# Attention: the last tile's output over the whole array, and the last q and k rows transposed first

### What is the reference?

```python
def _attn_ref(q, k, v, s):
    scale = 1.0 / np.sqrt(D)
    scores = scale * np.matmul(q, k.transpose(0, 1, 3, 2))
    causal = np.triu(np.ones((S, S), dtype=bool), k=1)
    cum = np.cumsum(np.maximum(s, 0.0), axis=-1)
    bias = -(cum[:, :, :, None] - cum[:, :, None, :])
    scores = np.where(causal, -1000000000.0, scores + np.minimum(bias, 0.0))
    scores = scores - np.max(scores, axis=-1, keepdims=True)
    attn = np.exp(scores)
    attn = attn / (np.sum(attn, axis=-1, keepdims=True) + 1e-09)
    return np.matmul(attn, v)

def reference(**kwargs):
    x = _attn_ref(q, k, v, s)              # then (B, S, H * D)
    x = _moe_ref(x=x, **moe_kwargs)
    return _moe2_ref(x=x, **moe2_kwargs)
```

### What was edited?

The buffers `oT` get 640 columns instead of 576, and DVE sets the last 64 to zero once. The output matmul of the last tile then takes 128 columns of `oT` as its weights and writes 128 partitions of `ps_r`, as that of the other tiles does; the scaling still reads the first 64 partitions of the last tile. In `turn_qk` the two transposes of the last rows of q and k, with their wait, go in front of the eight others, and DVE evicts them first.

```diff
-    oT = [sb(f"oT{n}", [P, SEQ]) for n in range(2)]
+    oT = [sb(f"oT{n}", [P, NT * P]) for n in range(2)]
...
             def evict_qk(i):
                 n = i % 2
-                dve.wait_ge(qk_ps, 2 * i + 1)
-                nc.vector.tensor_scalar(qT[n][:, 0:FULL], ps_s[QK_SLOT][:, 0:BANK], -HD ** -0.5, None, ALU.mult).then_inc(qk_out, 1)
                 dve.wait_ge(qk_end_ps, i + 1)
                 nc.vector.tensor_scalar(qT[n][:, FULL:SEQ], ps_r[:, 0:LAST], -HD ** -0.5, None, ALU.mult)
                 nc.vector.tensor_copy(kT[n][:, FULL:SEQ], ps_r[:, LAST:2 * LAST]).then_inc(qk_end_out, 1)
+                dve.wait_ge(qk_ps, 2 * i + 1)
+                nc.vector.tensor_scalar(qT[n][:, 0:FULL], ps_s[QK_SLOT][:, 0:BANK], -HD ** -0.5, None, ALU.mult).then_inc(qk_out, 1)
...
             nc.vector.memset(turner[:, :, :, :], 0.0).then_inc(turner_zeroed, 1)
+            for buf in oT:
+                nc.vector.memset(buf[:, SEQ:NT * P], 0.0).then_inc(oT_padded, 1)
...
             def turn_qk(i):
                 n = i % 2
                 pe.wait_ge(qk_in[n], 96 * (i // 2 + 1))
+                if i >= 2:
+                    pe.wait_ge(normed, NT * (i - 2) + 3)
+                for m, src in enumerate((q_raw[n], k_raw[n])):
+                    ins = nc.tensor.transpose(ps_r[:, LAST * m:LAST * (m + 1)], src[0:LAST, END, :], ident[0:LAST, 0:LAST])
+                ins.then_inc(qk_end_ps, 1)
                 if i:
                     pe.wait_ge(biased, nth(i - 1, 2, 1))
                 for m, src in enumerate((q_raw[n], k_raw[n])):
                     for t in range(END):
                         ins = nc.tensor.transpose(ps_s[QK_SLOT][:, BANK * m + P * t:BANK * m + P * (t + 1)], src[:, t, :], ident)
                     ins.then_inc(qk_ps, 1)
-                if i >= 2:
-                    pe.wait_ge(normed, NT * (i - 2) + 3)
-                for m, src in enumerate((q_raw[n], k_raw[n])):
-                    ins = nc.tensor.transpose(ps_r[:, LAST * m:LAST * (m + 1)], src[0:LAST, END, :], ident[0:LAST, 0:LAST])
-                ins.then_inc(qk_end_ps, 1)
...
                 if g == 0:
                     pe.wait_ge(turner_done, 4)
-                nc.tensor.matmul(ps_r[0:ROWS[t], 0:2 * PART], oT[i % 2][:, P * t:P * t + ROWS[t]], turner[:, i % PPB, :, :],
+                    pe.wait_ge(oT_padded, 2)
+                nc.tensor.matmul(ps_r[:, 0:2 * PART], oT[i % 2][:, P * t:P * (t + 1)], turner[:, i % PPB, :, :],
                                  start=True, stop=True).then_inc(o_ps, 1)
```

More of the change, by code:

```diff
@@ L113, in attention @@
     s_in, cum_out, wg_in, zero_out = sem("s_in"), sem("cum_out"), sem("wg_in"), sem("zero_out")
-    ident_in, table_in = sem("ident_in"), sem("table_in")
+    ident_in, table_in, oT_padded = sem("ident_in"), sem("table_in"), sem("oT_padded")
     qk_in, v_in, cb_in = ([sem(f"{x}{n}") for n in range(2)] for x in ("qk_in", "v_in", "cb_in"))
```

### Where does the old version spend its time?

How to read it: one execution, slowest core, us unless ns; L and a number is a source line. 1 busy time by engine, 2 the same in 40 slices (tenths; PEclk the granted TensorE clock), 3 DMA queues, 4 the chain that set the end, 5 groups by cost and what they waited for, 6 DMA issues and landing times.

```text
span 1035.9 us, 16505 instructions
## 1 busy us (share of the span) xinstructions
PE 1004.9 (97%) x5721; PEld 793.0 (77%) x5721; DVE 435.2 (42%) x1076; ACT 315.5 (30%) x798; POOL 364.7 (35%) x514
## 2 busy tenths in 40 slices
PE   6999999998799999999999979999999999999998
PEld 4666666667687777777777768988888888888887
DVE  5667777776444444444444435422121212212111
ACT  4777777772213322213200016411111111111110
POOL 5877766650777755546500014310010001000000
PEclk9999999999699999999999999999999999999999
DMA  6776556522576545445400534020020002001001
GB/s 172 181 188 155 144 143 148 147 52 54 150 237 202 177 145 140 141 132 155 122 22 26 176 100 155 2 61 1 0 65 18 1 1 82 1 1 41 1 1 40
DMA packets 119395, 97.86 MB, mean 94 GB/s; under 512 B 83762, under 2 KB 86195, under 8 KB 119316
## 3 DMA queue, kind: packets, MB, share of 16 engines
q1 hardware_dynamic: 99604, 54.45, 18.9%
q10 hardware_dynamic: 16272, 29.43, 9.9%
q0 software_dynamic: 3440, 12.91, 4.1%
HBM read 79.52 MB, written 17.54 MB: 94 GB/s over the span
## 4 chain that ended last, share of the span: by engine, by line
PE 73%; DVE 2%; DMA 1%; issue 0%; POOL 0%; ACT 0%; DVEq 0%; POOLq 0%
PE ps_hm L1290 19%; PE ps_ym L1306 15%; PE ps_h L979 14%; PE ps_y L994 14%; PE ps_z L1306 4%; PE ps_t L1015 2%; PE ps_z L1000 2%; PE ps_x L955 1%; PE ps_ut L1276 1%; PE ps_prob L707 0%; PE ps_u L1267 0%; DMA x<-ys_dram,slot_flat 0%; DVE in_row L634 0%; DVE x L1172 0%; PE ps_ym L1316 0%
## 5 line engine op out<-in xcount | busy, mean ns | idle before, releaser
L802 POOL TENSOR_TENSOR weights<-xw_raw,weights 128x512 fp32r<-128x512 f32 x112 | 143.5, 1290 | 72.3 <-ACT weights L863 71.2
L1190 DVE SCALAR_TENSOR_TENSOR hT_lo<-ps_hm,hT_hi 128x512 fp32r<-128x512 f32 (+1 forms) x80 | 51.0, 638 | 250.8 <-ACT hT_hi L1245 250.7
L979 PE MATMUL ps_h<-weights,xT_hi 128*128 (+1 forms) x400 | 140.9, 434 | 3.4 <-issue 1.8
L1245 ACT ACTIVATE hT_hi<-ps_hm 128x512 fp32r<-128x512 f32 (+1 forms) x80 | 44.4, 555 | 296.1 <-PE ps_hm L1290 295.9
L994 PE MATMUL ps_y<-weights,hidT_hi 128*128 (+1 forms) x400 | 128.1, 401 | 2.0 <-DVE hidT_lo L938 2.0
L863 ACT CAST weights<-xw_raw 128x512 fp32r<-128x512 f32 x112 | 68.8, 620 | 193.2 <-DMA xw_raw<-in_w 104.8
L1111 POOL DMA_INDIRECT x<-ys_dram,slot_flat x18 | 17.1, 947 | 292.3 <-DMA out_y<-x 182.7
L1290 PE MATMUL ps_hm<-uT_hi,wa_hi 128*128 128x512 f32 (+1 forms) x320 | 119.6, 374 | 0.4 <-DVE wa_lo L1147 0.4
L1290 PE MATMUL ps_hm<-uT_hi,wa_lo 128*128 128x512 f32 (+1 forms) x320 | 117.9, 368 | 0.0
L1290 PE MATMUL ps_hm<-uT_lo,wa_hi 128*128 128x512 f32 (+1 forms) x320 | 117.8, 368 | 0.0
L979 PEld LDWEIGHTS ps_h<-weights,xT_hi 128*128 128x128 f32 x400 | 75.5, 194 | 29.8 <-issue 15.0
(11 more groups left out here) (191 smaller groups left out, 1698.8 us busy)
## 6 DMA issues: line engine op xcount, KB each, us to landing
xw_raw<-in_w ACTq DMA_DIRECT2D x112, 256.0 KB, 2.9
cum_bc<-cum_dram SPq DMA_DIRECT2D x32, 288.0 KB, 3.8
ys_dram<-ys SPq DMA_DIRECT2D x25, 256.0 KB, 2.8
out_y<-x SPq DMA_DIRECT2D x18, 256.0 KB, 2.1
q_raw<-in_q SPq DMA_DIRECT2D x32, 128.0 KB, 2.5
k_raw<-in_k SPq DMA_DIRECT2D x32, 128.0 KB, 2.5
v_raw<-in_v SPq DMA_DIRECT2D x32, 128.0 KB, 2.5
pre_raw<-in_w SPq DMA_DIRECT2D x16, 256.0 KB, 3.2
```

The lines of the kernel that those rows point to most:

```text
L802: nc.gpsimd.tensor_tensor(piece(rank, p, 1), w_raw[(k - 1) % RAW], piece(rank, p, 0), ALU.subtract).then_inc(raw_used, 1)
L979: ins = nc.tensor.matmul(ps_h[half][:, :], x[:, xc], weights[:, w], start=(c == 0 and j == 0), stop=(c == DC - 1 and j == 2))
L1190: nc.vector.scalar_tensor_tensor(hT_lo[g % RING][:, 0:w], ps_h[g % 2][:, 0:w], 0.0, hT_hi[g % RING][:, 0:w], ALU.max, ALU.subtract).then_i ...
L1245: nc.scalar.activation(hT_hi[g % RING][:, 0:w], ps_h[g % 2][:, 0:w], ACT.Relu).then_inc(h_hi_done, 1)
```

### How long did it take before?

| | before |
|---|---|
| median of 3 runs | 1036.83 us (1034.37 to 1037.87) |
| profiled execution, its own time | 1037.7 us |
| span in its profile | 1035.9 us |
| mean granted TensorE clock | 0.990 |
| busy PE / DVE / ACT / POOL | 97% / 42% / 30% / 35% |

### Faster or slower?

New time over old: 0.996, so close to no change.

| | before | after |
|---|---|---|
| median | 1036.76 us (1034.37 to 1037.87, 6 runs) | 1033.17 us (1030.62 to 1033.77, 6 runs) |
| ratio | | 0.996, 95% interval 0.9947 to 0.9973 |
| span in the profile | 1035.9 us | 1032.0 us |
| start of the last output matmul | 241.22 us | 237.30 us |
| start to start of one pair of heads, steady | 14.16 us | 13.84 us |

The kernel became 3.6 us faster, 0.35%. The whole difference arises in the attention: its last output matmul starts 3.92 us sooner, and the spans differ by 3.9 us. Of the steady pairs alone it would be a little more: 13 pairs at 0.32 us are 4.2 us, but the changed kernel's first output matmul of a last tile came 0.32 us later (36.16 us against 35.84). "A pair" in the last line is the time from one output matmul of the last tile to the next one.

What follows compares the result with a forecast made beforehand. TensorE was taken to bound the attention stage. The terms -2.5 - 0.7 + 1.5 - 0.5 + 0.4 summed to -1.8 us, giving 1035.0 us, range 1032.6 to 1037.8.

Steps and rivals of the forecast that it cites:

- TensorE sets the pace, work moved on DVE is hidden: Attention stage: TensorE busy 98.38 of 100 us, DVE and ACT about 72, so only TensorE's own stream counts.
- The wait on the kT eviction goes, -2.5 us: Output matmul of tile 3 waits for DVE's eviction of kT's last rows, 2.5 us in all; this should go.
- It goes because the transposes and their evictions come first, and the eviction ends a 512-column pass sooner: With both small transposes and their evictions in front, the kT eviction ends about one 512-column pass sooner, removing the wait.
- One change of the tile shape less on TensorE, -0.7 us: Small q transpose, 272 ns against 222 for k, loses that step behind the 64-row scores: 14 times 50 ns.
- The whole-array output matmul, +1.5 and -0.5 us, and +0.4 us for the memsets: Full form 334 ns against 288, 32 times; probability transposes behind may give 0.5 us back; two memsets add 0.4 at start.
- No new wait in the early place: Early transposes need ps_r free: scaling ends at 129.63, TensorE arrives at 130.28, leaving 0.65 us of room.
- The strongest way to the other side: Whole-array output matmuls drain and load late, twice 100 ns in 16 pairs; old wait moves; about 1040 us, slower given 0.12.

### Why was the prediction right, and which of its terms were off?

The time fell from 1036.8 to 1033.2 us (ratio 0.996, interval 0.9947 to 0.9973), against a forecast of 1035.0 us in a range of 1032.6 to 1037.8. The direction and the mechanisms held; the gain was twice the one summed (3.6 us against 1.8), and its middle value lies beyond 0.3%, to which I had given a chance of 0.28; the interval reaches back to 0.27%. The measured time lies 0.6 us inside the low end of the range, so the width of the range covered a sum that was half too small.

**Main cause.** Two gains in TensorE's own stream, in the attention stage, which TensorE bounds (98.4% busy between 100 and 200 us before, 99.7% after). A wait of TensorE on DVE's eviction of the last k rows went (0.22 us a pair), and TensorE changes the shape of the tile that it uses (the rows by columns of the array) once less a pair (0.16 us). With both orders changed and no padding, the kernel took 1031.72 us (ratio 0.9945) and one pair of heads 13.78 us instead of 14.16. The zero-filled output matmul of the last tile costs 0.06 us a pair again: with it, 13.84.

**Point by point.**

- *TensorE sets the pace, work moved on DVE is hidden.* Right. DVE's stream got longer by the two memsets only and stayed near 73 of 100 us (72.2 before, 73.4 after).
- *The wait on the kT eviction goes, -2.5 us.* Right in kind. With DVE's order alone changed the wait vanished, a pair fell from 14.16 to 13.94 us and the last output matmul came 2.72 us sooner. The idle column shows only 0.18 us because it counts from the modelled end of the products, and without the wait the output matmul starts 0.07 us before that end (0.88 us behind the start of products that are given 0.95). Counted from start to start, the output matmul stood 1.13 us behind the start of the products with the wait and 0.88 without.
- *It goes because the transposes and their evictions come first, and the eviction ends a 512-column pass sooner.* Right in DVE's part: the kT eviction starts 0.14 us after the bias pass of tile 3 instead of 0.73. The earlier transposes, which I had put with it under one price, did nothing for the wait. DVE is busy with that bias pass until 131.61 us, and the last rows' transposes stood ready for it nearly at that moment even in their old place (the second starts at 131.42, for 0.22 us). What held the kT eviction back was the 0.6 us pass over the full q in front of it. With TensorE's order alone changed, the wait grew from 0.18 to 0.34 us and the pair stayed at 14.16.
- *One change of the tile shape less on TensorE, -0.7 us.* This is the term that was mis-sized. I took the difference of two durations, 272 and 222 ns. The true price is read from start to start, scores to products: 2.35 us against 2.19, 0.16 us, about 2.1 us over 13 pairs. The reverse test gives nearly the same, 0.15 us: with one more change of shape than before (DVE's order new, the last rows between full q and full k) the stretch took 2.50 us instead of 2.35 and the pair 14.08 instead of 13.94.
- *The whole-array output matmul, +1.5 and -0.5 us, and +0.4 us for the memsets.* The first two were about right: 0.11 us more in front of the last tile's output matmul and 0.05 less behind it, or 0.06 us over 16 pairs, 0.9 us. With padding alone the last output matmul came 0.88 us later, but 0.23 of that was there at the first output matmul of a last tile; beside the kernel with both orders changed, the padded one was 1.43 us later at the end and 0.89 at that first one. The memsets cost nothing: they ran from 5.48 to 5.66 us, while DVE stood idle, and its next instruction started at 6.92 us with them and at 6.93 without. What moved the first pairs stays open; DVE's first pass over the scores waited for GpSimd's bias until 13.32 us in the padded kernel and until 12.95 in the other.
- *No new wait in the early place.* Right: the early transposes waited for nothing but the first inputs; two waits of output matmuls on the scaling are left, 0.9 us in all, against 0.6 in one before.
- *The strongest way to the other side* (a drain twice in each pair, the old wait only moved on) is half there: the whole-array output matmul starts 0.11 us later behind its products, once a pair and not twice, and half of it comes back. The old wait did not come back in another place.

TensorE's order alone is worth nothing a pair, DVE's alone 0.22 us, both together 0.38 (last output matmul 0.1, 2.7 and 5.35 us sooner): the saved change of shape was swallowed by the wait as long as the wait ended on DVE. The sum came out too small through the term of the shape above all, about 2.1 us where 0.7 were forecast. The wait gave 2.7 where 2.5 were, and the padding with its memsets cost 0.9 where 1.4 were.

**Why a change of shape costs.** The weight loads point to it. PEld, timeline of the kernel before around the full and the last transposes:

```profile
start us, us, engine line op out<-in xcount [idle before <-releaser]
...
130.28 0.42 PEld L417 LDWEIGHTS ps_s<-ident,q_raw 128*128 128x128 f32 x4 [0.76 <-issue]
130.67 0.47 PEld L417 LDWEIGHTS ps_s<-ident,k_raw 128*128 128x128 f32 x4
131.31 0.13 PEld L422 LDWEIGHTS ps_r<-ident,q_raw 64*128 64x128 f32 x1 [0.17 <-issue]
```

The same of the kernel after:

```profile
start us, us, engine line op out<-in xcount [idle before <-releaser]
...
128.11 0.14 PEld L418 LDWEIGHTS ps_r<-ident,q_raw 64*128 64x128 f32 x1 [0.24 <-issue]
...
128.74 0.42 PEld L424 LDWEIGHTS ps_s<-ident,q_raw 128*128 128x128 f32 x4
```

Where the shape stays, the load starts ahead of its matmul: 0.42 us for the last rows of q behind the 64-row scores (128.11 and 128.53 us), 0.11 us for the full k behind the full q (130.67 and 130.78). Where it changes, load and first matmul start together (131.31 and 131.31 before; 128.74 and 128.74 after). This is so all through the steady part of both traces, from 40 to 225 us: behind a change the load leads by 0.00 to 0.04 us, within one shape by 0.05 us or more. The saved or added 0.15 us is about as long as one small load (0.13 to 0.14 us). The Trainium skill's page "TensorEngine Tiling (Array Packing)", section "Key Properties", says that changing the tiling mode drains TensorE. The traces fit that, at about 0.15 us for each change added or taken away in the q and k transposes, but no row shows a drain itself, and how much of the 0.15 us is the drain and how much the load that is no longer hidden was not told apart. It is not shown that every change costs that: moving the change in front of the output matmul instead of behind it made 0.11 us ahead and took 0.05 behind.

### What carries over to other kernels?

On an engine that is nearly always busy, price a reordering by start to start times over the whole stretch, not by durations or idle columns: the wait shown as 0.18 us was worth 0.22 a pair, a difference of 50 ns in one duration stood for 0.16. Where the order is free, group TensorE's work by the shape of tile it uses, and zero-fill to the full shape only where that removes a change rather than moving it. And when a wait ends on another engine's stream, look at what that engine does in front of the piece waited for: here moving one DVE pass was what freed TensorE, and without it TensorE's own saving was worth nothing.

### What did the runs show of the hardware?

- One change of the tile shape between 64*128 and 128*128 in a dense fp32 stream at full clock cost about 0.15 us, the weight load behind it starting only with its matmul (0.00 to 0.04 us ahead) instead of 0.05 to 0.43 us ahead.
- A wait's named releaser can be wrong by a hair: ACT's copy ended at 132.53 us and was named, while by the code the semaphore waited for came from the DVE copy that ended at 132.46. With TensorE's order as before, the same matmul also started 0.15 us after that copy's end.
- Spans of single profiles differ by some 4 us outside the changed stage. Behind the last output matmul the kernel before took another 794.7 us, the one with padding alone 790.9; the granted clock from 245 to 300 us was 0.84 in the one and 0.88 in the other (that this makes the 4 us is not shown). In this kernel a change of 2 us inside the attention is better read from the attention's own rows than from the whole time.
